# Moving routing and plan work between the evictions at the start of the routed experts

**Profile.** One profiled execution on the slowest core, in us unless ns is written; L12 is line 12 of the kernel. 1 busy time (PEld: TensorE's weight loads), 2 busy tenths in 40 slices (PEclk: granted clock), 3 DMA queues, 4 the chain that ended last, 5 costly groups with the idle time before them and its releaser, 6 DMA issues.

```text
span 2358.4 us, 40092 instructions
## 1 busy us (share of the span) xinstructions
PE 2311.1 (98%) x14262; PEld 2292.8 (97%) x14262; DVE 1067.6 (45%) x1878; ACT 722.3 (31%) x1261; POOL 528.3 (22%) x333
## 2 busy tenths in 40 slices
PE   7999999999999999999999999999999899999997
PEld 7999999999999999999999999999999899999997
DVE  9962444333233233333323323323346766666664
ACT  5651111111111111111111111111145556666664
POOL 5763202020120202202021020202024523233332
PEclk9999999999999999999999999999999999999999
DMA  6579000000000000000000000000004567777874
GB/s 157 123 182 57 3 24 27 0 27 0 27 27 0 27 0 27 3 24 27 0 27 0 27 27 0 27 0 0 10 33 162 167 204 243 239 239 251 258 249 115
DMA packets 78788, 179.00 MB, mean 76 GB/s; under 512 B 45376, under 2 KB 63552, under 8 KB 68496
## 3 DMA queue, kind: packets, MB, share of 16 engines
q1 hardware_dynamic: 65760, 156.29, 22.9%
q0 software_dynamic: 12976, 22.03, 4.4%
HBM read 155.88 MB, written 22.42 MB: 76 GB/s over the span
## 4 chain that ended last, share of the span: by engine, by line
PE 96%; DVE 2%; ACT 1%; issue 1%; DMA 0%; POOLq 0%; DVEq 0%; SPq 0%; ACTq 0%
PE bank L1464 42%; PE bank L1455 42%; PE bank L1376 2%; PE bank L1394 2%; PE bank L1627 2%; PE bank L1650 1%; PE bank L1391 1%; PE bank L1404 1%; PE bank L1578 1%; PE bank L1356 1%; PE bank L1526 1%; PE bank L1365 1%; PE bank L1520 0%; PE bank L1634 0%; DVE w_lo L1228 0%
## 5 line engine op out<-in xcount | busy, mean ns | idle before, releaser
L700 ACT ACTIVATE h_hi<-bank 128x384 fp32r<-128x384 f32 x512 | 252.1, 492 | 1331.1 <-PE bank L1455 1330.8
L1464 PE MATMUL bank<-w_hi,h_hi 128*128 128x384 f32 x1904 | 644.7, 339 | 12.6 <-DVE h_lo L1245 9.8
L1464 PE MATMUL bank<-w_lo,h_hi 128*128 128x384 f32 x1904 | 640.0, 336 | 0.0
L1464 PE MATMUL bank<-w_hi,h_lo 128*128 128x384 f32 x1904 | 639.3, 336 | 0.0
L1455 PE MATMUL bank<-x_hi,w_hi 128*128 (+1 forms) x1536 | 521.3, 339 | 0.0
L1455 PE MATMUL bank<-x_hi,w_lo 128*128 (+1 forms) x1536 | 519.6, 338 | 0.0
L1455 PE MATMUL bank<-x_lo,w_hi 128*128 (+1 forms) x1536 | 519.2, 338 | 0.0
L992 DVE SCALAR_TENSOR_TENSOR h_lo<-bank,h_hi 128x384 fp32r<-128x384 f32 x512 | 284.6, 558 | 394.4 <-ACT h_hi L700 380.2
L1003 DVE SCALAR_TENSOR_TENSOR acc<-bank,route,acc 128x384 f32 (+1 forms) x336 | 186.8, 611 | 571.1 <-PE bank L1464 570.9
L1464 PEld LDWEIGHTS bank<-w_hi,h_hi 128*128 128x128 f32 x1904 | 359.3, 189 | 13.7 <-issue 13.6
L533 POOL TENSOR_TENSOR w_hi<-raw,zero 128x1536 fp32r<-128x1536 f32 x32 | 88.0, 2751 | 1230.1 <-PE bank L1464 1198.6
(11 more groups left out here) (199 smaller groups left out, 2106.1 us busy)
## 6 DMA issues: line engine op xcount, KB each, us to landing
raw<-wts SPq DMA_DIRECT2D x80, 1536.0 KB, 6.9
qka_sb<-qka SPq DMA_DIRECT2D x48, 290.2 KB, 4.8
out_dram<-zrow SPq DMA_DIRECT2D x1, 5376.0 KB, 17.8
v_sb<-v SPq DMA_DIRECT2D x24, 192.0 KB, 2.6
x<-acc SPq DMA_DIRECT2D x8, 576.0 KB, 2.9
xg<-x,slot_in POOLq DMA_INDIRECT x55, 4.4
out_dram<-ys,slot_out POOLq DMA_INDIRECT x55, 6.8
x<-zrow SPq DMA_DIRECT2D x1, 768.0 KB, 19.8
```

The lines of the kernel that those rows point to most:

```text
L700: act.activation(h_hi[:, f], ps_h[f][:, 0:TW], ACT.Relu).then_inc(s_hh, 1)
L1464: mm = pe.matmul(ps_o[s][:, 0:DM], hx, w, start=(first and n == 0), stop=(last and n == 2))
```

**Old kernel.**

| what | value |
|---|---|
| time, median of 3 | 2356.52 us |
| the profiled execution's own time | 2360.19 us |
| its span | 2358.4 us |
| TensorE (PE) busy | 2311.1 us, 98% |
| VectorE (DVE) busy | 1067.6 us, 45% |
| ScalarE (ACT) busy | 722.3 us, 31% |
| GpSimd (POOL) busy | 528.3 us, 22% |
| mean granted TensorE clock | 0.992 |
| chain that ended last | PE 96%, DVE 2%, ACT 1%, issue 1% |

**Task.**

```python
for t in range(S):                                    # 4 batches, 8 heads, 768 steps, 48 wide
    state = alpha[:, :, t, :, None] * state + np.einsum('bhd,bhe->bhde', k[:, :, t], v[:, :, t])
    y[:, :, t] = np.einsum('bhd,bhde->bhe', q[:, :, t], state)
# first mixture, dense: x is 3072 x 384, w1[e] 384 x 1024, w2[e] 1024 x 384
P = np.exp(logits - logits.max())                     # then balanced 8 times over rows and columns
for e in range(E):
    out += P[:, e:e + 1] * (np.maximum(x @ w1[e], 0.0) @ w2[e])
# second mixture, routed
noisy_logits = x @ w_gate + np.log1p(np.exp(x @ w_noise)) * noise
top2 = np.argpartition(-noisy_logits, 2, axis=1)[:, :2]      # weights: softmax over the two
for e in range(E):
    for k in range(2):
        mask = top2[:, k] == e
        out[mask] += top2_w[mask, k, None] * (np.maximum(x[mask] @ w1[e], 0.0) @ w2[e])
```

**Modification.** On ScalarE the first routed weights are rounded after the third and the fourth eviction of the last dense step instead of after it. The exponential of the last step's gap goes behind the weighing of the second tile. On VectorE the residual of the first of these weights goes ahead of the next to last `take_logits`. From the fourth half (`at(3)`) on, hidden residuals go ahead of the choice of experts, of the last places and of the plan. The plan is cut into `plan_blocks`, `candidates`, `plan_pairs` and `plan_small`, one between evictions of successive halves, and weight residuals follow the evictions. On TensorE the last `ranks` moves from the second half of the second tile to the first half of the third. The work in each part is the same as before.

```diff
@@ ScalarE
             def routed_step(j):
...
                 for f in range(1, FC):
                     high_chunk(j + LAST_UNIT, f)
                     take_turned(j - 1, f - 1)
+                    if j == TS - 1 and f > 1:
+                        high_weights(0, at(0), f - 2)
...
             for j in range(1, TS):
                 routed_step(j)
-            high_weights(0, at(0), 0)
-            high_weights(0, at(0), 1)
             take_tokens(0, -EARLY)
...
-            gap_exp(TS - 1)
             high_weights(0, at(5), 1)
             weigh(0, 1 - EARLY)
+            gap_exp(TS - 1)
@@ VectorE
-            take_logits(TS - 2)
             low_weights(0, at(0), 0)
+            take_logits(TS - 2)
             low_weights(0, at(0), 1)
             give_places(TS - 3)
             low_tokens(0, -EARLY)
...
+            low_hidden2(0, at(3))
             choose(TS - 1)
-            low_hidden2(0, at(3))
             low_weights(0, at(5), 0)
+            low_hidden2(0, at(4))
             give_places(TS - 1)
             low_weights(0, at(5), 1)
-            plan_rest()
-
-            for k in range(2 - EARLY, 0):
-                run_step(0, k)
+            plan_blocks()
+            low_tokens(0, 3 - EARLY)
+            low_weights(0, at(6), 0)
+            low_hidden2(0, at(5))
+            low_weights(0, at(6), 1)
+            plan_pairs()
+            low_weights(0, at(7), 0)
+            low_hidden2(0, at(6))
+            low_tokens(0, 4 - EARLY)
+            low_weights(0, at(7), 1)
+            candidates()
+            low_hidden2(0, at(7))
+            low_weights(0, at(8), 0)
+            low_weights(0, at(8), 1)
+            plan_small()
+            low_hidden2(0, at(8))
+            low_weights(0, at(9), 0)
+            low_weights(0, at(9), 1)
+            low_tokens(0, 0)
+            low_hidden2(0, at(9))
+            for n in (10, 11):
+                for m in range(2):
+                    low_weights(0, at(n), m)
@@ TensorE
             up_half(0, 1 - EARLY, 1)
             for f in range(FC):
                 down_half(0, 1 - EARLY, 1, f)
-                if f == 1:
-                    pe.wait_ge(s_rc, TS - 1)
-                    ranks(TS - 1)
-            pe.wait_ge(s_rc, TS)
             for k in range(2 - EARLY, 0):
-                run_step(0, k)
+                up_half(0, k, 0)
+                for f in range(FC):
+                    down_half(0, k, 0, f)
+                    if k == 2 - EARLY and f == 0:
+                        pe.wait_ge(s_rc, TS - 1)
+                        ranks(TS - 1)
+                if k == 2 - EARLY:
+                    pe.wait_ge(s_rc, TS)
+                turn_gathered(0, k + 1)
+                up_half(0, k, 1)
+                for f in range(FC):
+                    down_half(0, k, 1, f)
```

More of the change, by code:

```diff
@@ L731, in gap_exp @@
                 act.activation(col[:, 2, 0:SUB], col[:, 2, 0:SUB], ACT.Exp).then_inc(s_ep, 1)
+            at = lambda n: n - 2 * EARLY
             def routed_step(j):
@@ L844, in _ @@
                 routed_step(j)
-            at = lambda n: n - 2 * EARLY
-            high_weights(0, at(0), 0)
-            high_weights(0, at(0), 1)
             take_tokens(0, -EARLY)
@@ L873, in _ @@
             high_weights(0, at(5), 0)
-            gap_exp(TS - 1)
             high_weights(0, at(5), 1)
             weigh(0, 1 - EARLY)
+            gap_exp(TS - 1)
             for k in range(2 - EARLY, 0):
-                run_step(0, k)
+                high_hidden(0, 2 * k)
+                weights_ahead(0, k, 0, 0)
+                weights_ahead(0, k, 0, 1)
+                take_tokens(0, k + 1)
+                high_hidden(0, 2 * k + 1)
+                weights_ahead(0, k, 1, 0)
+                weights_ahead(0, k, 1, 1)
+                weigh(0, k)
             def bodies(i, tiles):
@@ L1162, in tiles_of, with candidates @@
                                                     ALU.mult, ALU.add))
-            def small_tiles():
-                valid, row, expert, turn = (cand[:, x] for x in range(4))
+            valid, row, expert, turn = (cand[:, x] for x in range(4))
+            def candidates():
                 rest = slice(LATER - SPLIT_PAIRS, LATER)
@@ L1179, in small_tiles @@
                                                  ALU.add, ALU.subtract))
+            def small_tiles():
                 steps.link(dve.tensor_tensor_scan(turn, nth_small[:, 0], valid, 0.0, ALU.mult, ALU.add))
@@ L1203, in plan_early, with plan_blocks @@
                 dve.wait_ge(s_plan, 1)
-            def plan_rest():
+            def plan_blocks():
                 blocks_needed(count[:, 6])
@@ L1212, in plan_rest, with plan_pairs @@
                 steps.link(dve.tensor_tensor(count[:, 5], count[:, 4], count[:, 3], ALU.subtract))
+            def plan_pairs():
                 tiles_of(LATER, count[:, 5], count[:, 4], count[:, 3])
@@ L1216, in plan_rest, with plan_small @@
                 steps.link(dve.tensor_scalar(rounds(1, 0, 2), pairs(0), float(E - 1), None, ALU.min))
+            def plan_small():
                 small_tiles()
```

**Forecast.** TensorE was taken as the bound nearly everywhere (98% busy). Stalls and lost clock of about 22 us, less 7.5 to 9 us of new losses, were stated as a gain of 12 to 14 us: 2344 us, range 2337 to 2352.

**Effect.** New time over old: 0.9972, so close to no change.

The changed kernel takes 2351.32 us (median of 14 runs, 2349.83 to 2353.8), against 2357.36 us for the kernel before (14 runs, 2356.09 to 2361.03). The ratio is 0.9972, with a 95% interval of 0.9965 to 0.9979. The change makes the kernel 6.0 us faster; a gain of 12 to 14 us was forecast, and a time of 2344 us with a range of 2337 to 2352 us.

The account below looks back on a forecast made before the run.

Parts of the forecast that it names:

- three stalls of VectorE's making: TensorE waits before the first routed matmul and two first output matmuls: 13.9 us plus 8.0 of lost clock, about 22 us.
- the first stall: 4.12 us before the first routed matmul, awaiting tokens behind weight residuals and places; well under 1 us would remain.
- 2.4 us of waiting between the first up and down products: New wait before the first down product: its inputs need some 7 us after the tokens, the up product about 4.3.
- 2 us were allowed: VectorE: loss of 2 us where plan parts exceed the 3 us or so it can spare in one half.
- the 3 us that the forecast put down: Loss of 3 us: the plan, finished some 20 us later, holds the in-order queue loading next slots and weights.
- The forecast's three losses: New smaller stalls: 2.4 us before the first down product, 2 us for plan parts, 3 us for the late plan.
- The forecast's way to no gain: Late plan delays weight and token loads most of a half, several parts miss their room: about 2362 us; slower 0.05.
- The rival that VectorE's new order, or the weight residuals that now come later in it, cost the time: Rival for the signal-only run: time stays within 2 us of 2351; no chance given.

**Why the direction was right and the gain half of the forecast.**

The main cause of the measured outcome: the change took away three stalls of VectorE's making with their low-clock stretches, 21.9 us in all, but new losses of 15.7 us came in their place. The largest, 9.8 us, is that the finished plan came 17.6 us later (1901.47 against 1883.84 us), and SyncE waited for all of it before it loaded the sixth tile's slots. TensorE then stood 7.65 us for that tile's tokens and ran 4.3 us at half clock. With the next tiles' part of the plan announced as soon as it was made, and every engine's work in the same order, the kernel took 2340.5 us instead of 2351.3.

- Right: which stalls go. The forecast said that 4.12, 3.77 and 6.00 us of waiting and 8.0 us of lost clock, 22 us in all, hung on VectorE's order. The choice of experts and the plan no longer stand ahead of hidden residuals, and no stall of 3.77 or 6.00 us is left there; the first up product begins without a wait. From the first routed turn to the ninth half's down products the change won 16.4 us. No run puts the choice of experts or the plan back alone, so the shares of these two are read from traces.
- Right in the wait, but not in its clock: the first stall is partly replaced. The forecast put 2.4 us of waiting between the first up and down products, where VectorE's sums, ScalarE's row copy and the second part of a weight split take longer than the up product at full clock; it was 2.32 us. It left out the clock: the following 7.0 us were granted 0.76, a further 1.7 us. With the first weights put back after the dense evictions the kernel took 2354.3 us, so this part of the change is worth 3.0 us, not the 6.8 us (4.12 of waiting, 2.7 of clock) of the stall that it removed.
- Right: two parts of the plan are slightly too long for their places. 2 us were allowed. The wait of 0.79 us stands behind the first part of the plan (2.1 us of VectorE), the wait of 1.13 us behind the candidates for small tiles (2.0 us); with the candidates made earlier, where VectorE stood idle, the second was gone.
- Wrong: the 3 us that the forecast put down because the finished plan comes some 20 us later and holds the in-order queue that loads the next slots and weights. The mechanism was the right one and the delay was 17.6 us, but its price in the trace was 7.65 us of waiting and 2.15 us of clock, 9.8 us, and with only the signal moved the kernel was 10.8 us faster. This one term is 6.8 us too small. The forecast's three losses add up to 7.4 us, and 15.7 us were measured; most of the remaining difference is the clock after the first wait.
- Why that term was too small: the forecast named no row for its 3 us, and counted neither the time that a gather takes beside weight loads nor a drop of the clock. When the wait ended at 1901.5 us, the slots were followed by three weight units of 1.5 MB within 5 us, two of which it had held, and the second gather took 8.04 us. With the weight load held back until the gather had landed (one run), the gather took 3.46 us and the wait was 3.07 us. So about 3 us of the stall came from lateness alone and 4.6 us from sharing the DMA engines with weight loads. That 3.07 us equals the forecast's 3 us is chance: it is one part of the price, under a condition that the kernel does not have.
- The forecast's arithmetic is loose as well. Its losses of 2.4, 2 and 3 us make 7.4 us, not 7.5 to 9; and 22 less 7.5 to 9 leaves 13 to 14.5 us, not 12 to 14. This does not change the outcome: the measured gain is 6.0 us.
- The forecast's way to no gain, a late plan that delays loads and parts that miss their room, named the right cause, and one part of it came: the late plan cost 9.8 us, while the parts cost 1.9 us of waiting and no clock.
- The rival that VectorE's new order, or the weight residuals that now come later in it, cost the time by itself falls: with only the signal moved that order is the same, and there is no wait for a transfer in this stretch.

The Trainium skill, PSUM — Partial Sum Buffer, Engine vs sequencer instructions, says that the queues of ScalarE, VectorE and GpSimd are strictly first in, first out. The traces agree: moving the choice of experts behind the fourth half's residuals left no wait where 3.77 us had stood, with the same work on VectorE.

**What to carry to other kernels.**

When work that an in-order engine does in one piece is spread between its urgent duties, look for everything that waits for its end, and signal each consumer when its own share is ready: here one semaphore increment after the part of the plan that the next tiles need was worth 10.8 us, more than the 6.0 us of the reordering alone. Price a late transfer with the time that it takes beside what else is being loaded: a gather took 3.5 us without a 1.5 MB load beside it, and 6.7 to 9.2 us with them. After every stall in a TensorE-bound kernel, read the granted clock of the following window and add it to the price.

**What the runs showed that had not been expected.**

Where a transfer lands just in time, a small shift costs a stall and its clock. With only the signal moved, the gather landed 0.7 us before TensorE came for it. With the plan instead finished in VectorE's idle time a wait of 1.13 us was gone and TensorE came 1.25 us earlier, the gather landed 1.4 us later, and TensorE stood 1.99 us and had 5.1 us at a clock of 0.67. That kernel was 2.8 us slower than the one that kept the 1.13 us wait and only signalled earlier.

The clock followed stalls unevenly. After 2.32 us of waiting the next 7.0 us were granted 0.76, while around the waits of 0.79 and 1.13 us the stretch from 1830 to 1900 us shows 1.00. The same stall does not always cost the same clock either. The first stall of 4.12 us was followed by 5.3 us at 0.50 in the kernel before, but by 5.5 us at 0.69 with the first weights put back; the stall of 7.65 us by 4.3 us at 0.50 in the changed kernel, but by 4.3 us at 0.66 with the first weights put back. So the clock price of one stall, read from one execution, is uncertain by some 0.7 to 1 us here.

```profile
1830.00:1900.00 70.00, 67.73 (x485) 66.78 (x484) 51.97 (x129) 44.56 (x68) 30.91 (x22) 1.00 0.52 146
```
